# Last projection of an attention, mixing and gating block: one direct product, or seven block products

## What was changed

The last product is done as seven products of half-size blocks (k is the half of the channels in, the columns of the blocks are the two batches, the rows the two halves of the channels out). Each has 4 banks, 2 tiles and 24 matmuls, 168 in all in place of 192. GpSimd forms the sums of gated blocks in place in `ug` (`o1` to `o4`), 128x768 each, eight in all. `w_out` is loaded a second time, and GpSimd forms the sums of its blocks in the stage buffers (eight operations of 256 columns); ScalarE rounds them (`weight_sum`, four, between the splits of the phases before), GpSimd makes their low parts. VectorE splits the first 10 of 14 tiles, GpSimd makes the low parts of the last 4 (`late_split`). Every sum goes into PSUM on top of what is there, and VectorE adds a bank to `x` seven times four times. Left out of the diff below: the declarations of the new semaphores.

```diff
@@ -95,8 +95,10 @@
         t1_sg = vdead.take("t1_sg", [P, CHUNKS // 2, D])
         udead = Region(at_win, at_win + DT * D * 4)
         gate = udead.take("gate", [P, 2, HALF])
+        sum_hi = Region(vdead.end - DT * D * 4, vdead.end).take("sum_hi", [P, DT, 2, D // 2], F32R)
         vdead2 = Region(at_win + 3 * DT * D * 4, at_win + 4 * DT * D * 4)
         t2_sg = vdead2.take("t2_sg", [P, CHUNKS // 2, D])
+        sum_lo = Region(vdead2.end - DT * D * 4, vdead2.end).take("sum_lo", [P, DT, 2, D // 2], F32R)
         udead2 = Region(at_win + 2 * DT * D * 4, at_win + 3 * DT * D * 4)
         acc_a = udead2.take("acc_a", [P, DT, HALF])
         acc_b = [udead.take(f"acc_b{m}", [P, HALF]) for m in range(3)]
@@ -293,11 +301,18 @@
         add_load(("job", SG + A22), [cut(THIRD, 1, 1, w_sgT), cut(THIRD + 1, 1, 1, w_sgT)], (aop_ready, SG + A22 + 1), 2)
         add_load(("job", SG + A22 + 1), [cut(THIRD + 2, 1, 1, w_sgT)], (aop_ready, SG + A22 + 2), 0)
 
+        for n, buf in ((0, 3), (2, 1), (1, 2), (3, 0)):
+            add_load(("sums", n), [rows(w_out, n)], (sum_ready, DT), buf)
+
         def raw(job):
             buf = stage_of["job", job][0]
             if job % JOBS == A22 + 1:
                 return buffer(buf)[:, 0:HALF]
             return buffer(buf).rearrange("p (a t) -> p a t", a=2)
+
+        def weight_sums(n):
+            buf = stage_of["sums", (0, 2, 1, 3)[n]][0]
+            return buffer(buf).rearrange("p (a c) -> p a c", a=3)[:, 0:3:2, :]
 
         def operand_tile(job, low):
             ops, job = (aop, sgop)[job // JOBS], job % JOBS
@@ -349,7 +364,6 @@
             if name == "in_v":
                 p = next(p for p in phases if p.name == "ch" and p.b == b)
                 return [(x[:, m, cols], (dve_evac, p.evac0 + m + 1)) for m in range(DT)]
-            return [(ug[:, m, cols], (gated, (3 if b == ORDER[0] else 2) * DT + m + 1)) for m in range(DT)]
 
         def im(k, second, b):
             return b * CHUNKS + second * THIRD + k
@@ -428,8 +442,53 @@
         def acc(product, m):
             return acc_b[m][:, :] if product == 5 else acc_a[:, m, :]
 
-        for b in reversed(ORDER):
-            add_phase("out", b, tiles_of("out", b), 2 * DT, "dve")
+        PAIR = DT // 2
+
+        def ugblock(k, second, b):
+            return ug[:, second * PAIR + k, b * S:(b + 1) * S]
+
+        def gated_by(k, second, b):
+            return gated, (3 if b == ORDER[0] else 2) * DT + second * PAIR + k + 1
+
+        def right_out(product, k):
+            return {1: (ugblock(k, 0, 0), gated_by(k, 0, 0)),
+                    2: (ugblock(k, 1, 0), gated_by(k, 1, 0)),
+                    3: (ugblock(k, 1, 1), gated_by(k, 1, 1)),
+                    5: (ugblock(k, 0, 0), (o1_ready, k + 1)),
+                    6: (ugblock(k, 0, 0), (o2_ready, k + 1)),
+                    7: (ugblock(k, 0, 1), (o3_ready, k + 1)),
+                    4: (ugblock(k, 1, 0), (o4_ready, k + 1))}[product]
+
+        left, right_half = slice(0, D // 2), slice(D // 2, D)
+
+        def out_weights(product, k):
+            return {1: (wout_hi[:, k, left], wout_lo[:, k, left]),
+                    2: (wout_hi[:, PAIR + k, left], wout_lo[:, PAIR + k, left]),
+                    4: (wout_hi[:, PAIR + k, right_half], wout_lo[:, PAIR + k, right_half]),
+                    5: (sum_hi[:, k, 1, :], sum_lo[:, k, 1, :]),
+                    6: (sum_hi[:, PAIR + k, 1, :], sum_lo[:, PAIR + k, 1, :]),
+                    7: (sum_hi[:, k, 0, :], sum_lo[:, k, 0, :]),
+                    3: (sum_hi[:, PAIR + k, 0, :], sum_lo[:, PAIR + k, 0, :])}[product]
+
+        OUT_PRODUCTS = (
+            (1, 0, True, (0, 0), False),
+            (2, 4, True, (0, 0), True),
+            (5, 4, True, (1, 1), False),
+            (6, 0, False, (0, 1), False),
+            (7, 0, False, (1, 1), True),
+            (3, 4, False, (0, 1), True),
+            (4, 0, False, (1, 0), True),
+        )
+        out_phase, out_added = {}, {}
+        for product, bank0, fresh, (half, b), whole_sum in OUT_PRODUCTS:
+            p = add_phase("out", b, [right_out(product, k) for k in range(PAIR)], DT, "dve", bank0)
+            p.product, p.fresh, p.half, p.store = product, fresh, half, whole_sum
+            p.earlier = out_added.get((half, b))
+            out_added[half, b] = p.evac0
+            out_phase[product] = p
+        LATE = out_phase[3].tile0
+        OUT_TILES = LATE + 2 * PAIR
+        assert OUT_TILES == len(ring_tiles)
 
         def end_of(name, b):
             p = next(p for p in phases if p.name == name and p.b == b)
@@ -518,9 +577,9 @@
                     sp.dma_start(grow[:, :], g_row).then_inc(grow_in, 16)
                     sp.dma_start(bias[:, :], b_sg).then_inc(late_in, 16)
             for p in phases:
-                if p.name == "out":
+                if p.name == "out" and p.store:
                     for n in range(p.n_banks):
-                        m, t0 = n // 2, p.b * S + n % 2 * HALF
+                        m, t0 = p.half * PAIR + n // 2, p.b * S + n % 2 * HALF
                         sp.wait_ge(dve_evac, p.evac0 + n + 1)
                         sp.dma_start(outT[m * P:(m + 1) * P, t0:t0 + HALF], x[:, m, t0:t0 + HALF]).then_inc(out_done, 16)
             sp.wait_ge(out_done, 16 * B * 2 * DT)
@@ -645,21 +704,28 @@
                         still, cols = (wch_hi[:, k, f], wch_lo[:, k, f]), BANK
                         move = hi[:, 0:BANK], lo[:, 0:BANK]
                     else:
-                        w_hi, w_lo = {"in_u": (win_hi[0][:, k, :], win_lo[0][:, k, :]),
-                                      "out": (wout_hi[:, k, :], wout_lo[:, k, :])}[p.name]
+                        w_hi, w_lo = out_weights(p.product, k) if p.name == "out" else (win_hi[0][:, k, :], win_lo[0][:, k, :])
                         f, t = slice(m * P, (m + 1) * P), slice(half * HALF, (half + 1) * HALF)
                         still, move, cols = (w_hi[:, f], w_lo[:, f]), (hi[:, t], lo[:, t]), HALF
                     for j, (a, w) in enumerate(((0, 0), (0, 1), (1, 0))):
                         mm = pe.matmul(banks[p.bank0 + n][:, 0:cols], still[a], move[w],
-                                       start=(k == 0 and j == 0 and (p.name not in ("tok", "sg") or p.fresh)),
-                                       stop=(k == p.k - 1 and j == 2), skip_group_check=(p.name in ("tok", "sg")))
+                                       start=(k == 0 and j == 0 and (p.name not in ("tok", "sg", "out") or p.fresh)),
+                                       stop=(k == p.k - 1 and j == 2), skip_group_check=(p.name in ("tok", "sg", "out")))
                     return mm
 
                 def wait_tile(k):
-                    pe.wait_ge(split_lo, p.tile0 + k + 1)
-                    if p.name in ("tok", "sg"):
+                    r = p.tile0 + k
+                    if r >= LATE:
+                        pe.wait_ge(late_lo, r - LATE + 1)
+                    else:
+                        pe.wait_ge(split_lo, r + 1)
+                    if p.name == "out":
+                        pe.wait_ge(w_ready, len(weights))
+                        if p.product in (3, 5, 6, 7):
+                            pe.wait_ge(sum_ready, 2 * k + 2)
+                    elif p.name in ("tok", "sg"):
                         pe.wait_ge(aop_ready, p.job0 + (k // 2 if p.product == 4 else k) + 1)
-                    elif p.b == {"mix": 0, "ch": GROUPS - 1, "out": ORDER[1]}.get(p.name, ORDER[0]):
+                    elif p.b == {"mix": 0, "ch": GROUPS - 1}.get(p.name, ORDER[0]):
                         pe.wait_ge(w_ready, first[p.name] + k + 1)
 
                 def wait_bank(n):
@@ -694,6 +760,8 @@
                 wait_tile(p.k - 2)
                 wait_tile(p.k - 1)
                 for n in range(p.n_banks):
+                    if p.k == 2:
+                        wait_bank(n)
                     part(p.k - 2, n)
                     mm = part(p.k - 1, n)
                     if n < p.n_banks - 1 or not p.frees:
@@ -834,6 +902,11 @@
                     act.wait_ge(bank_full, p6.full0 + DT)
                 act.activation(operand_tile(job, 0), raw(job), ACT.Copy).then_inc(aop_hi_ready, 1)
 
+            def weight_sum(n):
+                act.wait_ge(wsum_ready, n // 2 + 1)
+                act.wait_ge(split_lo, gate_phase[5].tile0 + THIRD)
+                act.activation(sum_hi[:, (0, 2, 1, 3)[n], :, :], weight_sums(n), ACT.Copy).then_inc(sum_hi_ready, 1)
+
             def scale(b):
 
                 o = ORDER.index(b)
@@ -852,6 +925,8 @@
                 act.wait_ge(act_evac, p.evac0 + n + 1)
                 src = bias[:, HALF:S] if n < DT else shift[:, :]
                 act.activation(banks[n][:, 0:HALF], src, ACT.Copy).then_inc(seeded, 1)
+
+            late_jobs = {SG_TILE0 + 5 * THIRD + n: n for n in range(DT)}
 
             for i in range(NCH + 2):
                 if i == NCH:
@@ -898,6 +973,8 @@
                     if r == RING:
```

(77 more changed lines are left out.)

## What the kernel has to compute

```python
def _moe2_ref(x, w_in, g_ln, w_sg, b_sg, w_out):
    h = gelu_tanh(x @ w_in)                    # (2, 768, 1024)
    u, v = h[..., :512], h[..., 512:]
    v_n = (v - mean(v)) / sqrt(var(v) + 1e-06) * g_ln
    v_s = einsum('ts,bsd->btd', w_sg, v_n) + b_sg[None, :, None]
    gated = u * v_s
    return x + gated @ w_out                   # w_out is 512 x 512
```

## Where the time went without the edit

| | before |
|---|---|
| median of 3 runs | 354.95 us |
| profiled execution, its own time | 355.02 us |
| its span in the profile | 353.3 us |
| TensorE matmul busy | 347.7 us (98%), 2548 matmuls |
| VectorE busy | 250.0 us (71%) |
| ScalarE busy | 155.3 us (44%) |
| GpSimd busy | 152.6 us (43%) |

### Profiler output for the unedited kernel

One profiled execution on the slowest core, in us unless ns is written; L12 is line 12 of the kernel. 1 busy time (PEld: TensorE's weight loads), 2 busy tenths in 40 slices (PEclk: granted clock), 3 DMA queues, 4 the chain that ended last, 5 costly groups with the idle time before them and its releaser, 6 DMA issues.

```text
span 353.3 us, 6458 instructions
## 1 busy us (share of the span) xinstructions
PE 347.7 (98%) x2548; PEld 320.9 (91%) x2548; DVE 250.0 (71%) x351; ACT 155.3 (44%) x262; POOL 152.6 (43%) x114
## 2 busy tenths in 40 slices
PE   8999989999999999999999999999999999999996
PEld 6788878879999999999988888998899999999996
DVE  4967787876498887999658542891487499983604
ACT  2555736577521312462334342754329737232000
POOL 3134652326888860584158032598960047000000
PEclk9999999999999999999999999999999999999999
DMA  7976556501491300111164105043430000000404
GB/s 268 394 239 190 171 165 194 206 7 45 144 326 49 111 0 1 58 63 32 35 208 131 30 23 157 0 134 107 141 89 2 0 14 10 1 2 0 174 6 178
DMA packets 19473, 36.24 MB, mean 103 GB/s; under 512 B 2290, under 2 KB 7410, under 8 KB 19444
## 3 DMA queue, kind: packets, MB, share of 16 engines
q1 hardware_dynamic: 19296, 35.79, 30.7%
q10 hardware_dynamic: 148, 0.04, 0.1%
HBM read 32.68 MB, written 3.15 MB: 101 GB/s over the span
## 4 chain that ended last, share of the span: by engine, by line
PE 90%; DVE 5%; issue 3%; ACT 1%; DVEq 0%; ACTq 0%
PE bank L653 58%; PE ypair L653 18%; PE bank L621 5%; PE ypair L595 2%; PE bank L554 1%; DVE am L986 1%; PE bank L709 1%; PE ypair L585 1%; DVE x L976 1%; PE bank L608 1%; DVE frac L1065 1%; PE bank L570 1%; ACT sin L783 1%; DVE xl L969 0%; DVE st L996 0%
## 5 line engine op out<-in xcount | busy, mean ns | idle before, releaser
L653 PE MATMUL bank<-wtok,ring 128*128 128x384 f32 x216 | 39.3, 335 | 0.0
L653 PEld LDWEIGHTS bank<-wtok,ring 128*128 128x128 f32 x216 | 37.6, 188 | 0.2
L1004 DVE TENSOR_TENSOR ring<-x,ring 128x512 fp32r<-128x512 f32 (+1 forms) x20 | 24.5, 1250 | 16.8 <-ACT ring L802 16.6
L653 PE MATMUL bank<-sgop,ring 128*128 128x384 f32 x198 | 35.8, 335 | 0.0
L653 PE MATMUL bank<-aop,ring 128*128 128x384 f32 x198 | 35.4, 334 | 0.0
L1004 DVE TENSOR_TENSOR ring<-zr,ring 128x512 fp32r<-128x512 f32 x24 | 30.4, 1295 | 7.0 <-ACT ring L802 6.8
L653 PEld LDWEIGHTS bank<-sgop,ring 128*128 128x128 f32 x198 | 34.4, 188 | 0.5 <-DVE ring L1004 0.3
L653 PEld LDWEIGHTS bank<-aop,ring 128*128 128x128 f32 x198 | 34.4, 188 | 0.0
L1229 POOL TENSOR_TENSOR sgop<-stage,sgop 128x768 fp32r<-128x768 f32 (+1 forms) x11 | 22.7, 2094 | 24.6 <-ACT sgop L835 24.6
L1217 POOL TENSOR_TENSOR zr<-xn,cos 128x512 f32<-128x512 f32 x12 | 16.0, 1336 | 34.2 <-ACT cos L792 34.2
L802 ACT ACTIVATE ring<-x 128x512 fp32r<-128x512 f32 (+1 forms) x20 | 13.9, 711 | 24.8 <-PE bank L653 24.8
(11 more groups left out here) (159 smaller groups left out, 843.7 us busy)
## 6 DMA issues: line engine op xcount, KB each, us to landing
stage<-in_w_sgT SPq DMA_DIRECT2D x9, 384.0 KB, 3.1
q_in<-in_qT SPq DMA_DIRECT2D x12, 256.0 KB, 3.6
kT_in<-in_kT SPq DMA_DIRECT2D x12, 256.0 KB, 4.0
k_in<-in_k SPq DMA_DIRECT2D x12, 256.0 KB, 4.2
v_in<-in_v SPq DMA_DIRECT2D x12, 256.0 KB, 2.6
outT<-x SPq DMA_DIRECT2D x16, 192.0 KB, 1.9
stage<-in_w_tok_rT SPq DMA_DIRECT2D x6, 384.0 KB, 6.1
stage<-in_w_sgT SPq DMA_DIRECT2D x12, 192.0 KB, 2.4
```

Of the source, the lines that this page charges most:

```text
L653: mm = pe.matmul(banks[p.bank0 + n][:, 0:cols], still[a], move[w], start=(k == 0 and j == 0 and (p.name not in ("tok", "sg") or p.fresh)), ...
L1004: dve.tensor_tensor(ring[:, r % RING, 1, 0:n], src, ring[:, r % RING, 0, 0:n], ALU.subtract).then_inc(split_lo, 1)
```

## Measured

Run time went up by 2.3%.

The changed kernel takes a median of 362.93 us (362.53 to 365.25, 4 runs), against 354.89 us (354.57 to 355.44, 4 runs) for the kernel before beside it: 8.0 us slower, ratio 1.0229 with a 95% interval of 1.0202 to 1.0256. The profiled execution took 362.53 us; its span is 360.6 us.

The account below looks back on a forecast made before the run. The prediction took GpSimd's chain of sums and low parts, sharing SBUF with VectorE, to set the pace of the last product, plus an upstream delay; -4.2, +4.2 and +3.5 us gave 358.3 us, range 354.0 to 361.5.

Parts of the forecast that it names:

- The forecast's terms, -4.2, +4.2 and +3.5 us: Last product: 24 matmuls removed (-4.2), saving used up by GpSimd's chain and banks (+4.2); upstream delay from w_out sums (+3.5).
- the other side: Engines hinder each other less, GpSimd keeps up, upstream delay is absorbed: 352.0 us; chance of faster by over 0.2%: 0.14.
- the term for the sums of w_out, +3.5 us: Before the last product: GpSimd's w_out sums delay ScalarE's splits and VectorE's gating; block sums 4 us late.
- The reason: Gating stage: ScalarE waits for GpSimd's first four w_out sums, two splits behind it; gating begins near 305, not 301.70.
- The first product was to start 1 to 3 us late: Start of the last stage: the gating delay lasts because VectorE is 90% busy, so product 1 starts 1 to 3 us late.
- The term for the last stage: Last product: GpSimd's sums and low parts, about 24 us plus gaps, use up all 4.2 us; last matmul ends near 350.
- the first of these: Before product 5: it uses product 2's banks, which VectorE evacuates only after splitting a tile from the second pair of sums.

## Review

### Why the prediction was wrong, and where it was right

**The main cause.** The change saves 24 matmuls (4.2 us) and loses 12 us. Half of that, 6.1 us, goes to GpSimd's twelve operations on sums of `w_out` between 299 and 313 us, before the last product begins: while one of them works on SBUF, VectorE's operations with two inputs in SBUF are blocked, in a stretch where VectorE is busy nearly all the time and feeds TensorE. With nothing of `w_out` summed the kernel took 356.81 us in place of 362.93. With the roundings three splits later and the same operations and loads, but 8 columns in place of 256 or 512, it took 357.34 us, against 361.76 at full width with the same late roundings, and VectorE's six splits fell from 8.29 us back to 6.13.

**The direction was right, the size was not.** Forecast were 358.3 us and a range up to 361.5; measured, 362.93. (The forecast's terms, -4.2, +4.2 and +3.5 us, give 358.45 from the 354.95 us of the kernel before, and 4.2 us less than 354.95 is 350.75, not the 352.0 us given for the other side; neither slip matters here.)

**The step that failed is the term for the sums of w_out, +3.5 us.** Leaving them out gave 6.1 us back: a delay was foreseen there, and it was mis-sized. Three parts of it:

- The reason. The prediction let ScalarE stand before the unfinished sums, with two splits behind it. That wait was there (4.06 us), but with the roundings moved out of its way the kernel still took 361.76 us: the order is worth about 1.2 us at most. The operations that stretch beside GpSimd had been read from the rows and priced for the last stage, but not for the stretch before it, where VectorE had as little slack. There they cost 6.5 us of VectorE's time with the roundings moved.
- The first product was to start 1 to 3 us late; it started 5.6 us late (322.52 in place of 316.95 us). The last token-mixing product already waited 2.3 us, which the forecast had not seen at all, and product 1 another 2.1 us.
- The clock. After these two waits TensorE's granted clock was 0.50 for the first dozen matmuls of the last stage, which took 3.7 us in place of 2.1. The prediction had no term for this 1.6 us.

**The term for the last stage was nearly right in sum, wrong in place.** Forecast was that the 4.2 us saved are used up there, with GpSimd's last low part ready near 345 us and the last matmul ending near 350. With nothing of `w_out` summed, in the fastest run, whose clock was at full throughout, they came at 345.2 and 350.72 us, against 350.39 for the last matmul before the change. The median of ten such runs was still 1.5 us above the kernel before, and seven of them had a lower mean clock (0.995): where such a dip was seen in a profile it cost 1.5 us, for which the forecast had no term here either; with the sums of gated blocks left out instead, the kernel became 4.9 us faster. But GpSimd's last low parts kept nobody waiting. The waits were for banks that the next product reuses, before products 5 and 7: VectorE took them out late, since each split in front took up to 2.6 us in place of 0.95. The prediction had named the first of these.

**The way to the other side did not come.** A time of 352.0 us needed the two engines to hinder each other less than estimated; a split of gated blocks took 1.79 us on average in place of 0.95.

**What stays open.** What share of the 6.1 us is the clock's: product 1 began 5.6 us late, and the half clock behind it cost 1.6 us, but dips also came, later, in most runs without the sums. And whether some order of VectorE's queue would let the saving show. Two orders were tried with nothing of `w_out` summed, banks before splits (358.26 us) and block sums on VectorE in one lump (358.99 us), and both were slower than 356.81. In the second, 2.3 us went to half the clock behind the one long wait. Not tried was to form the sums of `w_out` in GpSimd's idle stretch, from 264 to 287.5 us in the kernel before, for which the stage buffers would have to be free.

### What to carry to other kernels

Before giving GpSimd work on SBUF because it is idle, look at what VectorE does in that stretch: if it is near 100% busy with operations that have two SBUF inputs, a good part of GpSimd's time comes out of VectorE's (6.5 us for 14.9 us here), and GpSimd needs about twice as long for the same operation (1.85 against 0.95 us for 128x768). VectorE's operations that read one input from PSUM were not hindered and may stand beside it. And a scheme that saves an eighth of a stage's matmuls is worth little where each product brings a sum, a rounding and a split with it and banks are reused by the very next product: price the helper engines per product before counting matmuls.

### What the runs showed of the hardware

- VectorE's operations with both inputs in SBUF stretch beside GpSimd's (128x384: 0.56 to 1.07 us; 128x768: 0.95 to 2.6 us), those with an input in PSUM do not (0.54 to 0.56 us), and GpSimd's stretch too (1.85 to 2.56 us). The Trainium skill ("GPSIMD Engine Reference", section "Performance versus the Vector engine") gives a ratio of 1.96 between the two engines for a float32 add. The traces agree for a float32 subtraction: 1.85 us on GpSimd against 0.96 us on VectorE for the same block sum, 1.9.
- TensorE's clock fell to half after idle waits, and not always: after waits of 2.3 and 2.1 us, with a busy stretch of 6.5 us between them, it did; after a wait of 2.57 us that began 8.6 us behind the end of one of 1.6 us, it did in one kernel and not in another; after waits of 1.2 and 2.6 us in the changed kernel's last product it did not. Twelve matmuls took 3.7 us in place of 2.1 behind waits of 2.09 us (the changed kernel) and 4.13 us (banks taken out first), a price of 1.6 us; the dip behind the 2.57 us cost 1.5 us; during a wait of 5.55 us the clock fell some 1.8 us before its end, stayed at half to 335.8 us, and cost 2.3 us. So a wait of some 2 us can cost nearly twice its length, and near that length one kernel differs from run to run (355.4 to 357.9 us with nothing of `w_out` summed).
